# Sparse attention ahead of two feed-forward layers: scores of the prologue kept in PSUM, bias and maximum in one VectorE operation, weight pieces rounded on GpSimd

## What was changed

The diff changes the prologue alone; in the woven stretches the same operations stay, except that `denominator` there is a small `tensor_reduce` instead of a `tensor_scalar`.

- Scores of the prologue go to the four banks of `ps_y` (step i to bank i modulo 4) and stay there: bias and maximum, then exp, read and write PSUM; the normalisation reads PSUM and writes `prob` in SBUF.
- Per head one `tensor_tensor_reduce` computes -scale times (bias + score) and its minimum, which is the negated maximum. The bias of each head is a table `bias` in bfloat16 that ACT writes ahead (8 operations of 128 columns, then 8 of 384). The instruction stream holds two instructions for each of these: the operation and a readout of 128x1.
- The normalisation of both heads is one `tensor_tensor` with `rden` broadcast. The 1e-9 is a constant second column of `rowsum`, and the denominator is a sum over two columns.
- Steps 0 to 3 (the first tile, which has no tile before it) take only 128 keys.
- ACT rounds no weights. POOL rounds and subtracts all sixteen pieces: whole (128x1024) for pieces 0 to 7, in four parts for pieces 8 to 15. `EARLY` (12) in `due` becomes `WHOLE` (8): SP issues one piece per two steps, not one and a half.
- `find_outside` (six tiny DVE operations) moves from the end of the prologue to the start of block 2's layer 1; two `memset`s go.

```diff
-EARLY = 2 * PIECES * 3 // 4
+WHOLE = PIECES
...
-                return len(stage1) + (i - 2) * EARLY // STEPS
+                return len(stage1) + (i - 2) * WHOLE // STEPS
...
+            def first_score(i):
+
+                pair, slot = i % PAIRS, (i // PAIRS) % 2
+                pe.wait_ge(qk_in[pair // 2], (i - pair) * 16 + 48)
+                if i >= 4:
+                    pe.wait_ge(prob_ready, 2 * (i - 3))
...
+            def first_bias(head, cut, at):
+                act.activation(bias[:, head, cut], dist[:, at:at + cut.stop - cut.start], ACT.Copy,
+                               scale=-slope(head) / SCALE).then_inc(bias_ready, 1)
+
+            def first_exps(i):
+                act.wait_ge(biased, 2 * i + 2)
+                cut = slice(0, first_keys(i) * P)
+                for h in range(2):
+                    act.activation(first_s(i)[:, h, cut], first_s(i)[:, h, cut], ACT.Exp, bias=negmax[:, i % 2, h:h + 1],
+                                   scale=-1.0, accum_out=rowsum[:, i % 2, h, 0:1]).then_inc(exped, 1)
...
+            def first_shift(i, h):
+
+                head = 2 * (i % PAIRS) + h
+                dve.wait_ge(scored, i + 1)
...
+                part = first_s(i)[:, h, cut]
+                dve.tensor_tensor_reduce(out=part, in0=bias[:, head, at:at + cut.stop], in1=part, scale=-SCALE, scalar=LEAST,
+                                         op0=ALU.add, op1=ALU.min, accum_out=negmax[:, i % 2, h:h + 1]).then_inc(biased, 1)
+
+            def first_normalised(i):
+                dve.wait_ge(rden_ready, i + 1)
+                if i >= 4:
+                    dve.wait_ge(prob_turned, i - 3)
+                width = first_keys(i) * P
+                dve.tensor_tensor(first_prob(i)[:, :, 0:width], first_s(i)[:, :, 0:width],
+                                  rden[:, i % 2, :].unsqueeze(2).to_broadcast([P, 2, width]), ALU.mult).then_inc(prob_ready, 2)
...
-                dve.tensor_scalar(den[:, i % 2, :], rowsum[:, i % 2, :], 1e-9, None, ALU.add).then_inc(den_ready, 1)
+                dve.tensor_reduce(den[:, i % 2, :], rowsum[:, i % 2], AX_X, ALU.add).then_inc(den_ready, 1)
...
-                if layer == 0 and n < EARLY:
+                if layer == 0 and n >= WHOLE:
...
-            for n in range(EARLY):
-                weights(0, order1, n)
-            for n in range(EARLY, 2 * PIECES):
+            for n in range(2 * PIECES):
```

More of the change, by code:

```diff
@@ L731, in _ @@
             steps = dict(exp=exps, turn_prob=turn_prob, attend=attend)
+            first_steps = dict(exp=first_exps, turn_prob=first_turn_prob, attend=first_attend)
+            act.wait_ge(dist_ready, 1)
+            for head in range(HEADS):
+                first_bias(head, slice(3 * P, 4 * P), D_FIRST)
             for what, arg in prologue_events():
-                if what in steps:
-                    steps[what](0, arg)
-                elif what == "weights":
-                    weights(arg)
+                if what in first_steps:
+                    first_steps[what](arg)
+                if what == "exp" and 1 <= arg <= PAIRS:
+                    act.wait_ge(dist_ready, 3)
+                    for head in (2 * arg - 2, 2 * arg - 1):
+                        first_bias(head, slice(0, 3 * P), D_ODD)
             def before(blk, m):
```

198 lines of the change are left out of this document (121 added, 77 removed).

## The program it belongs to

```python
def _attn_ref(q, k, v, n_global, n_local):        # B=2, H=8, S=768, D=64; n_global=8, n_local=96
    scores = scale * np.matmul(q, k.transpose(0, 1, 3, 2))
    keep = is_global | is_local                    # first 8 keys, or 0 <= row - key < 96
    scores = scores + bias                         # -slope(head) * distance
    scores = np.where(keep, scores, -1000000000.0)
    scores = scores - np.max(scores, axis=-1, keepdims=True)
    a = np.exp(scores)
    a = a / (np.sum(a, axis=-1, keepdims=True) + 1e-09)
    return np.matmul(a, v)
# x: (1536, 512)
h = x @ w_in;  g = max(h, 0) + alpha * min(h, 0);  x = g @ w_out      # layer 1, d_ff = 2048
h = x @ w_in2; g = P(h) / (Q(h) + 1e-6);           out = g @ w_out2   # layer 2
```

## Where the time went without the edit

| | us |
|---|---|
| median of 3 runs (685.32 to 686.14) | 685.65 |
| the profiled execution's own time | 685.47 |
| its span, first to last instruction | 683.7 |
| busy: PE / DVE / ACT / POOL | 641.8 / 528.0 / 329.8 / 306.5 |
| last `x_ready` of the prologue (end of L923) | 69.73 |
| first `score` matmul of the woven stretch | 74.00 |

### Profiler output for the unedited kernel

One profiled execution on the slowest core, in us unless ns is written; L12 is line 12 of the kernel. 1 busy time (PEld: TensorE's weight loads), 2 busy tenths in 40 slices (PEclk: granted clock), 3 DMA queues, 4 the chain that ended last, 5 costly groups with the idle time before them and its releaser, 6 DMA issues.

```text
span 683.7 us, 9533 instructions
## 1 busy us (share of the span) xinstructions
PE 641.8 (94%) x3072; PEld 509.2 (74%) x3072; DVE 528.0 (77%) x778; ACT 329.8 (48%) x660; POOL 306.5 (45%) x225
## 2 busy tenths in 40 slices
PE   4775999999999999999999998999999999999985
PEld 3444777777777777778888886888878888878764
DVE  8997666666466666655455459999989999899994
ACT  4774333333223333232111164777777777777671
POOL 4659300000000000000444477788878888788882
PEclk9897999999999999999999999999999999999997
DMA  6664111111001101001232220000010000100001
GB/s 196 205 199 138 36 28 28 44 39 28 27 8 47 27 27 53 10 0 62 67 111 99 93 62 0 1 1 0 1 62 0 0 0 0 61 1 0 1 1 65
DMA packets 38933, 31.29 MB, mean 46 GB/s; under 512 B 9008, under 2 KB 33264, under 8 KB 38896
## 3 DMA queue, kind: packets, MB, share of 16 engines
q1 hardware_dynamic: 38896, 30.83, 14.8%
HBM read 27.67 MB, written 3.15 MB: 45 GB/s over the span
## 4 chain that ended last, share of the span: by engine, by line
PE 70%; DVE 10%; POOL 8%; ACT 5%; issue 4%; DMA 0%; SPq 0%; DVEq 0%; POOLq 0%; ACTq 0%
PE ps_h L543 25%; PE ps_y L566 19%; PE ps_y L568 13%; POOL denom L1164 4%; PE ps_s L489 4%; POOL numer L1166 4%; PE ps_s L543 3%; PE ps_o L515 3%; PE ps_o L543 2%; PE ps_o L504 2%; ACT denom L705 2%; DVE prob L911 2%; DVE rowmax L891 2%; DVE xy_raw L911 2%; ACT h_sq L698 1%
## 5 line engine op out<-in xcount | busy, mean ns | idle before, releaser
L957 DVE RECIPROCAL denom<-denom 128x512 f32<-128x512 f32 x48 | 160.3, 3340 | 10.2 <-POOL denom L1164 10.2
L1157 POOL TENSOR_TENSOR win_lo<-stage,win_hi 128x1024 fp32r<-128x1024 f32 x8 | 19.2, 2402 | 274.5 <-DVE win_hi L934 274.5
L543 PE MATMUL ps_h<-xy_hi,win_hi 128*128 (+1 forms) x288 | 119.0, 413 | 0.7 <-DVE xy_lo L923 0.7
L543 PE MATMUL ps_h<-xy_lo,win_hi 128*128 (+1 forms) x288 | 113.0, 392 | 0.0
L543 PE MATMUL ps_h<-xy_hi,win_lo 128*128 (+1 forms) x288 | 113.0, 392 | 0.0
L1164 POOL TENSOR_TENSOR denom<-denom,q_abs 128x512 f32<-128x512 f32 x48 | 79.1, 1647 | 39.4 <-ACT denom L705 39.4
L685 ACT ACTIVATE g_hi<-g 128x512 fp32r<-128x512 f32 x48 | 30.3, 631 | 134.9 <-PE ps_y L566 128.9
L568 PE MATMUL ps_y<-wout_hi,g_hi 128*128 128x512 f32 x192 | 77.9, 406 | 9.1 <-DVE g_lo L969 9.0
L951 DVE TENSOR_TENSOR g_lo<-g,g_hi 128x512 fp32r<-128x512 f32 x48 | 33.2, 692 | 66.0 <-ACT g_hi L685 66.0
L1166 POOL TENSOR_TENSOR numer<-numer,h_sq 128x512 f32<-128x512 f32 x48 | 80.2, 1671 | 3.7 <-ACT numer L709 3.7
L566 PE MATMUL ps_y<-g_hi,wout_hi 128*128 128x512 f32 x192 | 80.8, 421 | 0.0
(11 more groups left out here) (132 smaller groups left out, 1215.4 us busy)
## 6 DMA issues: line engine op xcount, KB each, us to landing
stage<-in_w_in SPq DMA_DIRECT2D x8, 512.0 KB, 3.4
stage<-in_w_out SPq DMA_DIRECT2D x8, 512.0 KB, 3.4
qT<-in_q SPq DMA_DIRECT2D x48, 64.0 KB, 2.4
kT<-in_k SPq DMA_DIRECT2D x24, 128.0 KB, 2.3
vv<-in_v SPq DMA_DIRECT2D x24, 128.0 KB, 2.2
out<-xy_raw SPq DMA_DIRECT2D x12, 256.0 KB, 2.3
xy_raw<-in_w_in SPq DMA_DIRECT2D x4, 512.0 KB, 4.1
xy_raw<-in_w_out SPq DMA_DIRECT2D x4, 512.0 KB, 4.8
```

Of the source, the lines that this page charges most:

```text
L543: mm = pe.matmul(ps_h_at(layer, m), w[:, kc, cut], x[:, blk, kc, :], start=(kc == 0 and n == 0), stop=(kc == KC - 1 and n == 2))
L957: dve.reciprocal(denom[:, r, :], denom[:, r, :]).then_inc(inverse_ready, 1)
```

## Timing with the edit

Run time went down by 1.8%.

The median went from 685.89 us (four runs, 685.32 to 688.78) to 674.35 (four runs, 673.28 to 675.67): ratio 0.9822, 95% interval 0.9802 to 0.9843. The same kernel on a second chip, in the group of the last four experiments, gave 674.50 and 0.9818 (0.9799 to 0.9837). The profiled execution of after took 673.6, with a span of 671.9; that of before took 685.47.

The account below looks back on a forecast made before the run. VectorE was taken to bound the prologue. With the woven stretch starting at 62.3 instead of 74.00 and 2.0 us lost to the low clock, 9.7 us gained: 685.47 - 9.7 = 675.8 us, range 670.5 to 683.

Parts of the forecast that it names:

- 7.7 us of slack: SP's queue before: block 1's first-step loads land at 66.3, TensorE asks at 74.00; the change spends that slack.
- my term for all of them: Landing time of SP's weight pieces: 3.7 us from issue, taken for the first piece and for piece 10.

Follow-up runs that it names:

- e1: Changed kernel with the keys and queries of block 1's steps 0 and 1 loaded ahead of piece 13, not behind piece 15: 668.31 us, ratio 0.9738.
- e9: Changed kernel with both edits, block 1's first keys ahead of piece 13 (e1) and bias and maximum unfused (e8): 674.11 us, ratio 0.9815.
- e8: Changed kernel unfused: a scalar_tensor_tensor per head, then one tensor_reduce for both heads that writes the negated maximum: 676.5 us, ratio 0.9856.
- e5: Kernel before with GpSimd rounding and subtracting all sixteen pieces at the change's slower pace, attention as before: 691.81 us, ratio 1.0067.
- e4: Changed kernel with roundings of pieces 0 to 11 back on ScalarE, old pace of pieces, remainders in parts: 676.04 us, ratio 0.9844.
- e10: e7 with all sixteen remainders taken whole, not in four parts for pieces 8 to 15: 671.69 us, ratio 0.9785.
- e3: Changed kernel with the fused operation apart: tensor_tensor per head, one tensor_reduce over both heads, one small negation: 684.85 us, ratio 0.9963.
- e11: The changed kernel itself, unaltered, run again in the group of the last four experiments: 674.50 us, ratio 0.9818 to the kernel before.
- e12: e1 with 14 unread matmuls of 128x128 on the identity matrix where TensorE waits for step 4's keys: 666.33 us, ratio 0.9710.
- e2: Changed kernel with 16 unread matmuls of 128x512 in TensorE's gap ahead of the woven stretch's first scores: 671.34 us, ratio 0.9788.
- e6: Changed kernel with all sixteen remainders whole, instead of pieces 8 to 15 in four parts: 672.38 us, ratio 0.9783.
- e7: Changed kernel with block 1's first keys ahead of piece 12 and step 4's keys ahead of pieces 2 and 3: 666.82 us, ratio 0.9701.

## Review

### What to carry to other kernels

When a bound of the profile is taken away, look first at what stands in program order on the DMA queue between the old end and the next stage: a load that had 7.7 us of slack became the last to arrive, and moving it ahead of pieces that nobody needs yet brought another 5.6 us (e1). Fuse passes over data, not instructions, and judge the fusion where its time reaches the end (5.3 us in e9; in e8 2.3 to 2.6 by the median, and nothing by the marker of the execution traced). Whether work may move to GpSimd depends on the form of VectorE's operations beside it, and on where they meet: the same sixteen roundings cost 5 us beside the old forms, through a loss made in the first three steps (e5), and beside forms with an operand in PSUM the kernel with them on GpSimd is at least as fast as with them on ScalarE (e4). And check an expectation by its rows: e5's number came true and its reason did not.

### What the runs showed of the hardware

- **Small operations wait for GpSimd's large ones.** A `tensor_scalar` of 128x2 in SBUF took 1.96 us in e10; it ended at 61.63, and GpSimd's remainder of 128x1024 at 61.61. A `tensor_tensor` with both operands in SBUF does it too: on the DVE timeline of e3, GpSimd's first piece begins at 8.90, inside the preparation of the distances:

```profile
9.09 1.01 DVE L922 TENSOR_SCALAR xy_raw_lo<-xy_raw_lo 128x256 f32<-128x256 f32 x1
10.13 2.52 DVE L923 TENSOR_TENSOR dist<-xy_raw_lo 128x256 bf16<-128x256 f32 x1
12.58 1.15 DVE L924 TENSOR_TENSOR dist<-xy_raw_lo 128x128 bf16<-128x128 f32 x1
```

  In the changed kernel the same three were over at 9.5, and GpSimd began at 9.57 (9.27 in e11, still unharmed). This near miss decides up to 4 us of the start. VectorE begins step 1 at 9.50 to 9.58 in the changed kernel, e11, e1, e4 and e12, at 10.36 to 10.40 in e2, e6 and e7, at 12.57 in e10, 13.76 in e3, and 14.22 in e5, where the kernel before had 10.60. It may be why e3 spreads from 678 to 687; that wasn't tested. The Trainium skill ("SBUF — State Buffer", "Who interferes with whom") says that an operation with two SBUF inputs contends with a GpSimd one that reads SBUF, and that `tensor_scalar` can enter a mode that shares the pair; the trace agrees on both, 0.42 against 2.52 us for the first. It also agrees that one SBUF input does not: 426 ns in all 24 fused operations.
- **A wait and the clock.** Behind 4.49 and 4.42 us of waiting TensorE's scores took 2.07, behind 3.50 they took 1.86 (e6), behind 3.06 they took 1.13 (e8), behind 2.08 1.12 (e2). But a wait of 2.00 was followed by a granted clock of 0.50 in e9, and one of 2.04 by scores of 2.07 in e7. In the kernel before, the 3.23 of the earlier trace rows stand ahead of a clock of 0.50, but the scores ahead of that wait had taken 2.04, 1.91 and 1.73 too, under a recorded clock of 1.00. What TensorE did ahead of the wait differs between these cases, so they give no rule. At 17.74 and 20.85 of the changed kernel, too, matmuls of double duration stand under a recorded clock of 1.00, so durations are to be read as well. The stretch of the first, in the changed kernel:

```profile
18.00:19.00 1.00, 1.00 (x3) 0.82 (x4) 0.00 (x0) 0.00 (x0) 1.00 (x1) 1.00 1.18 264
```

- **The landing time of a transfer isn't a constant.** The eight pieces into `xy_raw` took 5.7 and 5.6 us to land in the changed prologue (medians of four each), those into `xy_raw_lo` 3.7 and 4.5, against the 3.7 of the earlier trace rows; that one number was my term for all of them.
